# Attention turns of a fused kernel: product steps between scores and values, bias tables and pieces spread over the turns

**Profile.** One profiled execution on the slowest core, in us unless ns is written; L12 is line 12 of the kernel. 1 busy time (PEld: TensorE's weight loads), 2 busy tenths in 40 slices (PEclk: granted clock), 3 DMA queues, 4 the chain that ended last, 5 costly groups with the idle time before them and its releaser, 6 DMA issues.

```text
span 811.2 us, 13803 instructions
## 1 busy us (share of the span) xinstructions
PE 792.2 (98%) x4702; PEld 745.8 (92%) x4702; DVE 459.9 (57%) x1015; ACT 332.2 (41%) x706; POOL 501.2 (62%) x463
## 2 busy tenths in 40 slices
PE   9999989999999999999999999999999999999997
PEld 7667767999999999999999899999999999989986
DVE  6876675622633623625766438459478478776620
ACT  5477784522521521522443427327227136323211
POOL 3488996595765765668496438938838839922200
PEclk9999999999999999999999999999999999999999
DMA  8933563955644645646199722472571571558401
GB/s 304 372 108 118 195 212 138 395 210 210 222 168 184 216 161 212 200 158 234 64 339 385 269 80 91 152 271 74 176 269 61 179 257 53 194 199 290 149 26 56
DMA packets 49563, 155.18 MB, mean 191 GB/s; under 512 B 5952, under 2 KB 7248, under 8 KB 49488
## 3 DMA queue, kind: packets, MB, share of 16 engines
q1 hardware_dynamic: 45104, 145.67, 49.9%
q10 hardware_dynamic: 4320, 8.52, 3.0%
q0 software_dynamic: 64, 0.03, 0.1%
HBM read 103.31 MB, written 50.88 MB: 190 GB/s over the span
## 4 chain that ended last, share of the span: by engine, by line
PE 70%; POOL 17%; DVE 6%; ACT 3%; issue 3%; DMA 1%; DVEq 0%; ACTq 0%; SPq 0%
PE bank L50 22%; PE bank L52 22%; PE bank L51 22%; POOL al L1222 4%; POOL sl L1939 4%; POOL pr L490 3%; PE bank L619 2%; PE bank L602 2%; ACT ah L1216 1%; PE bank L592 1%; POOL bl L1279 1%; DMA fold_mt_raw<-m3t 1%; DVE fold_wo_l L204 1%; POOL raw L1188 1%; ACT sh L1733 0%
## 5 line engine op out<-in xcount | busy, mean ns | idle before, releaser
L50 PE MATMUL bank<-bh,ah 128*128 128x384 f32 x672 | 225.3, 335 | 1.7 <-DVE parts L2003 0.8
L52 PE MATMUL bank<-bh,al 128*128 128x384 f32 x672 | 224.5, 334 | 0.0
L51 PE MATMUL bank<-bl,ah 128*128 128x384 f32 x672 | 224.5, 334 | 0.0
L50 PEld LDWEIGHTS bank<-bh,ah 128*128 128x128 f32 x672 | 126.1, 188 | 4.2 <-DVE parts L2019 1.6
L51 PEld LDWEIGHTS bank<-bl,ah 128*128 128x128 f32 x672 | 126.2, 188 | 0.1
L52 PEld LDWEIGHTS bank<-bh,al 128*128 128x128 f32 x672 | 126.2, 188 | 0.0
L1233 POOL TENSOR_TENSOR w2l<-raw,w2h 128x1024 fp32r<-128x1024 f32 x24 | 57.8, 2413 | 90.1 <-ACT w2h L1228 89.8
L1152 POOL TENSOR_TENSOR al<-raw,ah 128x512 fp32r<-128x512 f32 x48 | 61.0, 1289 | 39.9 <-ACT ah L1132 39.6
L50 PE MATMUL bank<-hh,w2h 128*128 128x384 f32 x256 | 85.5, 334 | 0.0
L51 PE MATMUL bank<-hl,w2h 128*128 128x384 f32 x256 | 85.5, 334 | 0.0
L52 PE MATMUL bank<-hh,w2l 128*128 128x384 f32 x256 | 85.5, 334 | 0.0
(11 more groups left out here) (164 smaller groups left out, 1653.1 us busy)
## 6 DMA issues: line engine op xcount, KB each, us to landing
raw<-weights SPq DMA_DIRECT2D x56, 512.0 KB, 3.5
splits<-ah SPq DMA_DIRECT2D x24, 896.0 KB, 4.1
splits<-al SPq DMA_DIRECT2D x24, 896.0 KB, 6.4
ah<-splits SPq DMA_DIRECT2D x48, 256.0 KB, 3.5
al<-splits SPq DMA_DIRECT2D x48, 256.0 KB, 4.3
ah<-splits SPq DMA_DIRECT2D x24, 384.0 KB, 4.8
al<-splits SPq DMA_DIRECT2D x24, 384.0 KB, 6.1
k<-k SPq DMA_DIRECT2D x8, 704.0 KB, 6.4
```

The source lines that it names most:

```text
L50: nc.tensor.matmul(out, wh, xh, start=start, stop=False, skip_group_check=adds_on)
L51: nc.tensor.matmul(out, wh, xl, start=False, stop=False, skip_group_check=adds_on)
L52: return nc.tensor.matmul(out, wl, xh, start=False, stop=stop, skip_group_check=adds_on)
```

**Timings so far.**

| | before |
|---|---|
| median of 3 runs | 812.86 us (812.76 to 812.9) |
| profiled execution: time, span | 812.71 us, span 811.2 us |
| TensorE busy | 792.2 us (98%) |
| VectorE, ScalarE, GpSimd busy | 459.9 (57%), 332.2 (41%), 501.2 us (62%) |
| TensorE busy in 90 to 110, 110 to 130 us | 18.83, 17.14 us of 20 |
| chain that ended last, by engine | PE 70%, POOL 17%, DVE 6%, ACT 3% |

**Task.**

```python
def _attn_ref(q, k, v, n_global, n_local):      # q, k, v: (2, 8, 768, 64); n_global 8, n_local 96
    scores = scale * np.matmul(q, k.transpose(0, 1, 3, 2))
    rel = pos[:, None] - pos[None, :]
    is_global = pos[None, :] < int(n_global)
    is_local = (rel >= 0) & (rel < int(n_local))
    dist = np.where(is_global & ~is_local, float(n_local), np.abs(rel).astype(np.float32))
    scores = scores + (-slopes[:, None, None] * dist[None, :, :])[None]
    scores = np.where(is_global | is_local, scores, -1000000000.0)
    a = np.exp(scores - np.max(scores, axis=-1, keepdims=True))
    a = a / (np.sum(a, axis=-1, keepdims=True) + 1e-09)
    return np.matmul(a, v)

def _moe_ref(x, domain_probs, w1, w2):          # x: (1536, 512), 4 experts, width 1024
    p = domain_probs / (domain_probs.sum(-1, keepdims=True) + 1e-09)
    for e in range(E):
        out += p[:, e:e + 1] * (np.maximum(x @ w1[e], 0.0) @ w2[e])

def _moe2_ref(x, w1, w2, w3, w_out):
    return (((x @ w1) * (x @ w2)) @ w3) @ w_out
```

**Change tried.** On TensorE a turn's order is now scores, two product steps, attention, transposes; it was scores, attention, transposes, product steps. The first step's high part of w_out is made on VectorE instead of ScalarE, and the first step runs as three passes over the four blocks. Two of the eight bias tables are made ahead of the turns, and the other six one a turn, in turns -2 to 3, with their inputs moved to memory that stays free; the gates' sums move from turn 0 to ahead of the turns. On GpSimd the first sums of weights move from turn -1 to turn 1, and the pieces of activations after turn 12 stand in every other turn, the last three behind the turns; on ScalarE the splits are dealt out anew, the last two behind the turns.

```diff
@@ -108,6 +108,7 @@
         self.wo_loaded = [sem(f"fold_wo_loaded{g}") for g in range(KF)]
         self.first_loaded = [sem(f"fold_first_loaded{s}") for s in range(2)]
         self.mt_loaded = [sem(f"fold_mt_loaded{s}") for s in range(4)]
+        self.wo_first = sem("fold_wo_first")
         self.wo_hi = sem("fold_wo_hi")
         self.wo_lo = sem("fold_wo_lo")
         self.first_hi = sem("fold_first_hi")
@@ -179,7 +180,7 @@
             act.wait_ge(self.first_loaded[s], 16)
             self.nc.scalar.activation(self.mt_h[0][:, self.half(s)], self.mt_raw[0][:, self.half(s)],
                                       ACT.Copy).then_inc(self.first_hi, 1)
-            self.high_wo(act, s)
+        self.high_wo(act, 1)
         self.high_tile(act, 1)
         for g in range(2, 6):
             self.high_wo(act, g)
@@ -194,13 +195,23 @@
             self.store(act, f)
         self.high_tile(act, self.WIDE + 1)
 
+    def first_wo(self, dve):
+        dve.wait_ge(self.wo_loaded[0], 16)
+        self.nc.vector.tensor_copy(self.wo_h[:, self.half(0)],
+                                   self.wo_raw[:, self.half(0)]).then_inc(self.wo_first, 1)
+
+    def first_low(self, dve, s):
+        c = self.half(s)
+        dve.wait_ge(self.first_hi, s + 1)
+        self.nc.vector.tensor_tensor(self.mt_l[0][:, c], self.mt_raw[0][:, c], self.mt_h[0][:, c].bitcast(F32),
+                                     ALU.subtract).then_inc(self.first_lo, 1)
+
     def low_wo(self, dve, g):
         nc, c = self.nc, self.half(g)
-        if g < 2:
-            dve.wait_ge(self.first_hi, g + 1)
-            nc.vector.tensor_tensor(self.mt_l[0][:, c], self.mt_raw[0][:, c], self.mt_h[0][:, c].bitcast(F32),
-                                    ALU.subtract).then_inc(self.first_lo, 1)
-        dve.wait_ge(self.wo_hi, g + 1)
+        if g:
+            dve.wait_ge(self.wo_hi, g)
+        else:
+            dve.wait_ge(self.wo_first, 1)
         nc.vector.tensor_tensor(self.wo_l[:, c], self.wo_raw[:, c], self.wo_h[:, c].bitcast(F32),
                                 ALU.subtract).then_inc(self.wo_lo, 1)
 
@@ -221,23 +232,29 @@
         return hi_lo_products(self.nc, self.ps(f)[:, :], (self.mt_h[j % 2][:, c], self.mt_l[j % 2][:, c]),
                               (self.wo_h[:, self.half(g)], self.wo_l[:, self.half(g)]), g == 0, g == KF - 1)
 
-    def lows(self, f):
-
-        nc, c, d = self.nc, slice(f * P, (f + 1) * P), self.half(0)
-        nc.tensor.matmul(self.ps(f)[:, :], self.mt_h[0][:, c], self.wo_l[:, d], start=False, stop=False)
-        return nc.tensor.matmul(self.ps(f)[:, :], self.mt_l[0][:, c], self.wo_h[:, d], start=False, stop=False)
-
     def warm_up(self, pe, blank, blank_ready):
         pe.wait_ge(blank_ready, 1)
         for _ in range(WARM_UPS):
             self.nc.tensor.matmul(self.bank[7][:, 0:P], blank, blank, start=True, stop=True)
 
+    def first_step(self, pe):
+
+        parts = (self.mt_h[0], self.wo_h), (self.mt_h[0], self.wo_l), (self.mt_l[0], self.wo_h)
+        for n, (m, w) in enumerate(parts):
+            if n == 0:
+                pe.wait_ge(self.first_hi, 1)
+                pe.wait_ge(self.wo_first, 1)
+            elif n == 1:
+                pe.wait_ge(self.wo_lo, 1)
+            else:
+                pe.wait_ge(self.first_lo, 1)
+            for f in range(self.WIDE):
+                self.nc.tensor.matmul(self.ps(f)[:, :], m[:, f * P:(f + 1) * P], w[:, self.half(0)],
+                                      start=n == 0, stop=False)
+
     def first_half(self, pe):
-        pe.wait_ge(self.wo_hi, 1)
-        for f in range(self.WIDE):
-            self.nc.tensor.matmul(self.ps(f)[:, :], self.mt_h[0][:, f * P:(f + 1) * P], self.wo_h[:, self.half(0)],
-                                  start=True, stop=False)
-        for g in range(KF):
+        self.first_step(pe)
+        for g in range(1, KF):
             j = g // 2
             if j == 0:
                 pe.wait_ge(self.first_lo, g + 1)
@@ -245,10 +262,7 @@
                 self.wait_low(pe, j)
             pe.wait_ge(self.wo_lo, g + 1)
             for f in range(self.WIDE):
-                if g == 0:
-                    last = self.lows(f)
-                else:
-                    last = self.step(f, g, j, (g % 2) * PIECE + f * P)
+                last = self.step(f, g, j, (g % 2) * PIECE + f * P)
                 if g == KF - 1:
                     last.then_inc(self.product, 1)
             if g % 2 and g < KF - 1:
@@ -286,7 +300,7 @@
 class Setup:
 
 
-    def __init__(self, nc, sem, at, n_both, gate_in, gates_dram):
+    def __init__(self, nc, sem, at, at_high, n_both, gate_in, gates_dram):
         self.nc, self.n_both, self.gate_in, self.gates_dram = nc, n_both, gate_in, gates_dram
 
         def sb(name, shape, dt=F32):
@@ -306,8 +320,10 @@
         self.tables_at = at.at
         self.bias_w = sb("bias_w", [P, H * WIN])
         self.bias_0 = sb("bias_0", [P, H * P])
+        dist, keep = sb("bias_dist", [P, CELLS]), at_high(nc, "bias_keep", [P, CELLS])
         self.cells_at = at.at
-        self.tmp = [sb(f"bias_tmp{i}", [P, CELLS], I32 if i < 2 else F32) for i in range(9)]
+        self.tmp = [sb(f"bias_tmp{i}", [P, CELLS], I32 if i < 2 else F32) for i in range(7)] + [dist, keep]
+        sb("bias_spare", [P, CELLS])
         self.blank_ready = sem("blank_ready")
         self.n_loaded = sem("n_loaded")
         self.g_loaded = sem("g_loaded")
@@ -538,6 +554,8 @@
     def bias_and_max(self, dve, u):
         w, r, head = self.width(u), u % 2 * 2, u // UPP % KD * 2
         table = self.setup.bias_w if u % UPP else self.setup.bias_0
+        if u % UPP == 0 and u < KD * UPP:
+            dve.wait_ge(self.setup.bias_ready, head + 2)
         dve.wait_ge(self.scored, u // 2 + 1)
         if u >= NS:
             dve.wait_ge(self.turned, u - NS + 1)
@@ -620,10 +638,12 @@
                                              self.pt[u % 2][:, col:col + P], start=m == 0, stop=m == len(tiles) - 1)
         last.then_inc(self.attended, 1)
 
+    def next_scores(self, pe, c):
+        if 0 <= c + 3 < COUPLES:
+            self.scores(pe, c + 3)
+
     def tensor(self, pe, c):
         u = 2 * c
-        if 0 <= c + 3 < COUPLES:
-            self.scores(pe, c + 3)
         if 0 <= u < UNITS:
             self.attend(pe, u)
             self.attend(pe, u + 1)
@@ -2340,7 +2360,7 @@
         low = Area(lay["hh"], lay["x_stage"])
         high = Area(lay["parts"], end)
         fold = Fold(nc, sem, lay, low, high, bank, m3t.rearrange("(f p) n -> f p n", p=P), m_out, folded)
-        setup = Setup(nc, sem, low, n_both, gate_in, gates)
+        setup = Setup(nc, sem, low, high, n_both, gate_in, gates)
         cells = Area(setup.cells_at, lay["x_stage"])
         dense = Dense(nc, sem, lay, bank, weights, folded, gates, x_dram, x_stored, out, fold, setup.g_stored)
         x_stage = [nc.alloc_sbuf_tensor_at(f"x_stage{s}", [P, PER_OUT * P], F32, offset=lay["x_stage"] + 2 * KB * s)
@@ -2397,35 +2417,33 @@
             fold.scalar(act)
             with act.If(setup.windows_fit(act) == 1):
                 for c in turns:
-                    stored = 0 <= c <= folded_by and c % FOLD_TURNS == 0
-                    f = fold.WIDE + c // FOLD_TURNS
+                    windows.scalar(act, c)
+                    if c in (2, 6, 10):
+                        dense.up_sums_high(act, c // 4)
+                    if c in (3, 7, 11):
+                        dense.up_raw_high(act, c // 4)
+                    if c == folded_by:
+                        act.wait_ge(windows.x_out, OUTS0)
+                        dense.b_split_high(act, B11, 0)
+                    if c == folded_by + 2:
+                        dense.b_split_high(act, T1, 0)
+                    if c == folded_by + 5:
+                        dense.b_split_high(act, T2, 0)
+                    if c == folded_by + 7:
+                        dense.b_split_high(act, B21, 0)
+                    if c == folded_by + 9:
+                        dense.b_split_high(act, B22, 0)
+                    f = fold.WIDE + (c + 1) // FOLD_TURNS
+                    stored = -1 <= c < folded_by and (c + 1) % FOLD_TURNS == 0
                     if stored:
                         fold.copy_out(act, f)
-                    windows.scalar(act, c)
-                    if c in (1, 6, 10):
-                        dense.up_sums_high(act, c // 4)
-                    if c in (2, 7, 11):
-                        dense.up_raw_high(act, c // 4)
-                    if c == folded_by + 1:
-                        dense.b_split_high(act, T1, 0)
-                    if c == folded_by + 3:
-                        dense.b_split_high(act, T2, 0)
-                    if c == folded_by + 5:
-                        dense.b_split_high(act, B21, 0)
-                    if c == folded_by + 7:
-                        dense.b_split_high(act, T3, 0)
-                    if c == folded_by + 9:
-                        dense.b_split_high(act, T4, 0)
```

(57 more changed lines are left out.)

**Outcome.** Change in run time: -0.27%.

| | before | after |
|---|---|---|
| median of 20 runs | 812.82 us (812.49 to 814.35) | 811.17 us (809.22 to 812.32) |
| ratio after/before, 95% interval | | 0.9973 (0.9966 to 0.998) |
| profiled execution: time, span | 812.71, 811.2 us | 810.6, 807.2 us |
| first 128x384 product of the dense part starts at | 133.24 us | 127.26 us |
| ScalarE's last copy of the output starts at | 805.71 us | 803.06 us |

The change makes the kernel 0.27% faster, 1.65 us at the medians; 6.4 us (812.8 to 806.4) were forecast, with a range of 803.5 to 809.8.

A forecast was written before the change was run, and what follows sets the result against it. TensorE was taken to bound the kernel nearly everywhere, so only its idle time could be won, with GpSimd's chain alone setting the turns after 12. 2.5 + 4 = 6.5 us off 812.9 gave 806.4 us, range 803.5 to 809.8.

The forecast's parts named there:

- 2.5 us in the first turns: Attention's waits for GpSimd's scaled probabilities: moved tables, sums and product steps win nearly all idle time between 36 and 50 us.
- 4 us behind turn 12: Turns after 12, on GpSimd's chain alone: three of nine pieces leave the turns, winning 3 to 4.5 us.
- their products start later than that, so I expect little given back: Behind the turns: deferred T3 and T4 come some 5.4 us behind the last scaling, their products later still.
- the moved steps change nothing in turns 0 to 11: Product steps moved between scores and attention: no effect in turns 0 to 11, where TensorE has no gaps.
- the 3 to 4.5 forecast: Turns after 12: us won by three pieces of 1.78 us leaving GpSimd, until TensorE's work or VectorE's chain limits.
- The strongest way to the other side: Pieces behind the turns hold the first expert's T3 and T4 products and weight pieces, tables delay VectorE's copies: 815 us.
- I expected nothing from it: First step: 0.7 us of waiting for ScalarE goes, but the second tile's load holds the chain until 8.6 us.

**Why the prediction was wrong.**

I forecast 806.4 us as the sum of 2.5 us in the first turns and 4 us behind turn 12, with little given back. The kernel took 811.17 us against 812.82. The main cause is the step "their products start later than that, so I expect little given back": the sums T3 and T4 (sums of blocks of activations, 128x768 each) that the change puts behind the turns gave back 2.7 us within 7 us of the first dense product. The second step that failed is "the moved steps change nothing in turns 0 to 11": they cost 2.0 us.

The balance, by the starts of the same matmuls in the two profiled runs:

| stretch | forecast us | measured us |
|---|---|---|
| first turns, up to turn 2's scores | -2.5 | -3.2 |
| turns 2 to 12 | 0 | +2.0 |
| turn 12 to the first dense product | -4 | -4.7 |
| the next 7 us of the dense part | 0 | +2.7 |
| the rest of the dense part | 0 | +0.6 |
| from the last matmul to the end | 0 | +0.5 |
| sum | -6.5 | -2.1 |

**The turns.** Both gains were real and a little larger than forecast. TensorE waited 6.1 us for GpSimd's scaled probabilities before and never after. With the pieces behind turn 12 dealt out as before the dense part started 3.5 us later, so GpSimd's three pieces fewer are what freed these turns, and their 3.5 us lie within the 3 to 4.5 forecast. The other 1.2 of the 4.7 us are not theirs: 0.8 us are the half clock behind turn 20 in the profiled run of before, which a kernel that does the same work at full clock won as well, and 0.4 us came with the new order of the steps, alone in the kernel before too.

In the first turns the number was right in part by luck. I had put the 2.5 us down to the bias tables that leave VectorE's chain and to GpSimd's moved sums, with the product steps to fill what is left. But in the kernel before the order of the steps by itself (with ScalarE's copies placed to match) won 2.3 us, the tables 0.2, and the moved sums nothing, up to turn 2's scores. The parts don't add up to 3.2 us: tables and sums together, without the new order, were 2.4 us ahead at turn 1, and lost 1.7 of it in the next two turns. How the 3.2 us divide among them stays open.

**The deferred pieces.** I had counted when the products of T3 and T4 start, and they do start late enough. I had not counted who else stands in the queues. ScalarE splits T3 and T4 before it copies the first product's bank, and T4's sum is GpSimd's second operation of 1.8 us and more behind its last low part. So product 2, which needs neither, waited 1.67 us for that copy, and the next product 0.48 us for VectorE behind T4's low part; with the slower start behind each gap, 2.7 us. Moving only T3's sum to VectorE in turn 22 removed ScalarE's wait and took the kernel to 808.53 us; moving T4's low part behind VectorE's first sum as well removed the other, and gave 807.66 us, with 0.7 us given back in place of 2.7. The new pieces alone in the kernel before showed the same two waits and left its time unchanged, 812.34 us. The strongest way to the other side that I had named put a loss at this very place, but in the products of T3 and T4 themselves, at 815 us; no product waited for these. The loss was in products that need nothing of them, and the sum had no term for either.

**The order of the steps.** "The moved steps change nothing in turns 0 to 11, where TensorE has no gaps" was wrong by 2.0 us, 0.20 us in each of ten turns. No idle row shows it. In the old order the steps follow the transposes, and both use TensorE's array as 128x128: from the start of the last transpose to that of the first step 0.03 us pass. The scores use 64 rows and the attention 64 columns. Old order, then new (start, duration; TensorE alone):

```profile
61.24 1.09 PE L602 MATMUL bank<-ident,pr 128*128 128x128 f32 x8
62.09 0.47 PE L50 MATMUL bank<-fold_wo_h,fold_mt_h 128*128 128x512 f32 x1
...
63.33 0.40 PE L52 MATMUL bank<-fold_wo_h,fold_mt_l 128*128 128x512 f32 x1
63.66 1.13 PE L592 MATMUL bank<-k,q 64*128 64x256 f32 x8
```

```profile
60.02 1.09 PE L620 MATMUL bank<-ident,pr 128*128 128x128 f32 x8
61.04 1.14 PE L610 MATMUL bank<-k,q 64*128 64x256 f32 x8
62.10 0.50 PE L50 MATMUL bank<-fold_wo_h,fold_mt_h 128*128 128x512 f32 x1
...
63.37 0.40 PE L52 MATMUL bank<-fold_wo_h,fold_mt_l 128*128 128x512 f32 x1
63.69 1.09 PE L637 MATMUL bank<-pt,v 128*64 128x128 f32 x16
```

Eight transposes up to the next operation take 0.85 us in the old order and 1.02 in the new one. A full turn takes 4.50 us, then 4.70. The new order alone in the kernel before lost 2.0 us in the same ten turns too. With the steps behind the transposes again from turn 4 on, and ScalarE's first two copies kept early, nothing more was lost from turn 5 to turn 12. With the two waits behind the turns mended as well, the last matmul came 1.5 us earlier for it; the times, 806.87 and 807.66 us, have overlapping intervals. That the order costs this is shown; that the change of the array's shape is the reason is inferred from these distances, as no run changed the shape alone. The Trainium skill's page "TensorEngine Tiling (Array Packing)", section "Key Properties", says "Mode switching requires drain"; by that rule the new order has four switches a turn and the old one three, and this trace agrees, at 0.20 us for the one more.

**The first step.** I expected nothing from it, since TensorE would then wait for the second tile, and so it was: the wait at the first step (0.7 us) went, one of 0.8 us came at the first step on the second tile, and with the old first step the dense part started at 127.2 us as well. Whether it costs something in time (809.81 us without it) stays open.

**The rest.** 0.6 us are lost in small waits spread over the dense part from 400 us on; in the profiled runs of the edited kernels that part is 0.1 to 0.4 us, so it varies from run to run and I give no cause. Between the profiled run (2.1 us faster) and the medians (1.65 us) stands the clock: in 14 of the changed kernel's 20 runs TensorE's mean clock was 0.997, and their spans are 807.3 to 808.9 us, against 805.7 to 807.2 for the six others. A kernel with the same hole in TensorE's work behind the turns, the changed one with the old first step, showed the half clock at 134 to 138 us, at a cost of 1.6 us; none of the 15 runs of the three kernels with T3's sum in turn 22, which have a shorter hole or none, had a mean clock under 0.999. That the hole brings the low clock is thus likely and not shown: no run added a hole to a kernel without one.

**What to carry to other kernels.**

When work is moved from a crowded stretch to the place behind it, look not at when its own result is needed, but at what stands behind it in each engine's queue: here a copy of 0.5 us that needed nothing of it cost 1.7 us of the 6.0 that the turns had won. An order of matmuls that fills a wait is worth it only in those turns that have the wait; in the others it can cost, here 0.20 us a turn where no engine waited, most likely by one change of the array's shape more, so try operations of one shape side by side. And take a gain from the start of the same late instruction in both traces, since the span can hold or leave out a record at its end.

**What the runs showed of the hardware that was not expected.**

- One step of another array shape between TensorE's operations has a price that shows as no idle time in the profile: the last of a turn's transposes starts 0.20 us ahead of scores on 64 rows, and 0.03 us ahead of a 128x512 step with the shape of the transposes.
- A VectorE operation with two inputs in SBUF can last as long as a GpSimd operation beside it. A table row of 128x128 took 0.28 us ahead of the turns and up to 1.94 us among them, and ended 0.15 us behind GpSimd's:

```profile
53.07 2.03 POOL L1162 TENSOR_TENSOR al<-a_sum,ah 128x768 fp32r<-128x768 f32 x1
53.31 1.94 DVE L414 SCALAR_TENSOR_TENSOR bias<-bias_dist,bias_keep 128x128 f32<-128x128 f32 x1
```

  VectorE's biases and maxima, which read one input from SBUF and the other from PSUM, kept their 0.42 us beside GpSimd. The Trainium skill's page "VectorE: DVE Perf Modes", section "Two Vector instructions with no wait between them", speaks of a second SBUF read interface "shared with GpSimd", which fits.
- A stretch of 3.4 us at half clock cost 0.8 us among the last turns, where TensorE at full clock is idle for 0.6 us of the same 3.4, and a stretch as long cost 1.6 us in the dense part, where it runs through. What half clock costs depends on what TensorE would have waited for anyway.
